# Bucket codes of queries and keys copied apart, the query codes stored in the order of the score tiles

**Trace summary.** One profiled execution on the slowest core, in us unless ns is written; L12 is line 12 of the kernel. 1 busy time (PEld: TensorE's weight loads), 2 busy tenths in 40 slices (PEclk: granted clock), 3 DMA queues, 4 the chain that ended last, 5 costly groups with the idle time before them and its releaser, 6 DMA issues.

```text
span 686.7 us, 12380 instructions
## 1 busy us (share of the span) xinstructions
PE 658.4 (96%) x3719; PEld 580.1 (84%) x3719; DVE 484.8 (71%) x1003; ACT 347.7 (51%) x775; POOL 344.9 (50%) x319
## 2 busy tenths in 40 slices
PE   6899999999999999999999997999999989999997
PEld 3788788888888897999889986899889778898896
DVE  5999999999999974534645588655555896556534
ACT  3788888888888983411344342522233523232210
POOL 4987778887555514000001044665568765666530
PEclk9999999999999999999999999999999999999999
DMA  7543434454333002000000011121111123112002
GB/s 250 182 124 116 135 120 142 144 154 124 92 92 93 24 2 85 0 1 1 1 0 1 1 62 61 48 76 63 61 61 62 62 94 122 62 66 94 25 0 93
DMA packets 18709, 51.41 MB, mean 75 GB/s; under 512 B 2481, under 2 KB 4657, under 8 KB 18673
## 3 DMA queue, kind: packets, MB, share of 16 engines
q1 hardware_dynamic: 17328, 45.45, 20.1%
q0 software_dynamic: 1344, 5.51, 2.6%
HBM read 47.75 MB, written 3.19 MB: 74 GB/s over the span
## 4 chain that ended last, share of the span: by engine, by line
PE 65%; DVE 15%; issue 15%; DVEq 1%; ACT 1%; ACTq 0%
PE bank L578 19%; PE bank L580 18%; PE bank L579 18%; DVE PTl L1224 6%; DVE negated L1204 3%; PE bank L628 3%; PE bank L640 1%; PE bank L642 1%; DVE Q L1177 1%; PE bank L597 1%; PE bank L596 1%; PE bank L651 1%; DVE BL L1334 1%; PE bank L695 1%; DVE den L1230 0%
## 5 line engine op out<-in xcount | busy, mean ns | idle before, releaser
L956 ACT ACTIVATE Pe<-bank,neg_max 128x768 f32<-128x768 f32 x96 | 87.1, 907 | 29.6 <-DVE negated L1204 29.2
L1204 DVE TENSOR_SCALAR_CACHE_REDUCE negated<-bank 128x768 bf16<-128x768 f32 x96 | 91.5, 954 | 12.9 <-PE bank L597 9.5
L1224 DVE TENSOR_TENSOR PTl<-bank,PTh 128x384 fp32r<-128x384 f32 x192 | 97.5, 548 | 2.3 <-ACT PTh L951 1.8
L628 PE MATMUL bank<-cst,Pe 128*128 128x128 f32 x576 | 85.6, 280 | 8.8 <-DVE PTl L1224 8.6
L951 ACT ACTIVATE PTh<-bank 128x384 fp32r<-128x384 f32 x192 | 86.3, 494 | 7.6 <-PE bank L628 7.5
L628 PEld LDWEIGHTS bank<-cst,Pe 128*128 128x128 f32 x576 | 64.3, 140 | 26.3 <-DVE PTl L1224 14.0
L578 PE MATMUL bank<-BH,W1H 128*128 128x384 f32 x224 | 76.1, 340 | 7.9 <-DVE U4s L1365 3.8
L578 PE MATMUL bank<-W2H,Hh 128*128 128x512 f32 x192 | 75.9, 395 | 2.3 <-issue 1.2
L579 PE MATMUL bank<-W2L,Hh 128*128 128x512 f32 x192 | 75.9, 395 | 0.0
L580 PE MATMUL bank<-W2H,Hl 128*128 128x512 f32 x192 | 75.6, 394 | 0.0
L580 PE MATMUL bank<-BH,W1L 128*128 128x384 f32 x224 | 75.4, 336 | 0.0
(11 more groups left out here) (152 smaller groups left out, 1572.0 us busy)
## 6 DMA issues: line engine op xcount, KB each, us to landing
w_pair<-w_ch SPq DMA_DIRECT2D x16, 1024.0 KB, 4.9
q_raw<-qqT SPq DMA_DIRECT2D x16, 384.0 KB, 5.1
k_raw<-kkT SPq DMA_DIRECT2D x16, 384.0 KB, 5.6
qk_raw<-qkT SPq DMA_DIRECT2D x15, 384.0 KB, 3.2
v_raw<-v SPq DMA_DIRECT2D x16, 192.0 KB, 4.6
out<-X SPq DMA_DIRECT2D x12, 256.0 KB, 2.1
rows<-code_rows SPq DMA_DIRECT2D x15, 192.0 KB, 4.6
w_raw<-w_spT POOLq DMA_DIRECT2D x6, 384.0 KB, 3.5
```

Of the source, the lines that this page charges most:

```text
L628: last = nc.tensor.transpose(bank[:, PT_BANK + j, r * P:(r + 1) * P], Pe[n % 2][:, k * P:(k + 1) * P], ident)
L956: nc.scalar.activation(Pe[n % 2][:, :].rearrange("p (c n) -> p c n", c=2), bank[:, 2 * (n % 2):2 * (n % 2) + 2, 0:C], ACT.Exp, bias=neg_ma ...
L1204: nc.vector.tensor_scalar(halves(negated[:, :]), bank[:, 2 * (n % 2):2 * (n % 2) + 2, 0:C], -SCALE, 3.0e38, ALU.mult, ALU.min, accum_out=n ...
L1224: nc.vector.tensor_tensor(PTl[m][part], bank[:, PT_BANK + j, 0:C].rearrange("p (k q) -> p k q", k=HC), f32(PTh[m][part]), ALU.subtract).th ...
```

**Starting point.**

| what | value |
|---|---|
| time, median of 3 runs (lowest to highest) | 690.5 us (690.43 to 690.56) |
| the profiled execution: time, span | 689.21 us, 686.7 us |
| busy of the span: TensorE matmul, VectorE, ScalarE, GpSimd | 96%, 71%, 51%, 50% |
| end of attention, about | 257 us |
| one head in its middle | 15.10 us |

**Computes.**

```python
# q, k, v: 2 x 8 heads x 768 tokens x 64;  proj: 64 x 6
q_bits = (einsum('bhsd,dk->bhsk', q, proj) > 0)
k_bits = (einsum('bhsd,dk->bhsk', k, proj) > 0)
q_bucket = sum(q_bits * 2 ** arange(6), axis=-1)          # 0..63
k_bucket = sum(k_bits * 2 ** arange(6), axis=-1)
mask = q_bucket[:, :, :, None] == k_bucket[:, :, None, :]
scores = where(mask, q @ k.T / 8, -1e9)
attn = softmax(scores)
out = attn @ v
# then a gated layer with a 768 x 768 spatial product, and a 512 -> 2048 -> 512 layer, both in float32
```

**Patch.** The code matmul becomes two: queries to PSUM partitions 0 to 3, keys to partitions 32 to 35. VectorE copies the query codes and, while copying, puts them in tile order (within each group g by tile t, then by p). ScalarE copies the key codes, behind its high parts of the tile n % 6 == 2. `code_rows` becomes all queries, then all keys, written by two DMAs, each with a semaphore wait of its own. Both one-hots then read 768 neighbouring codes; the query one-hot takes them in runs of 32. ScalarE's loop runs one trip less, with that trip written out behind it, since the last one copies no codes.

```diff
...
             def spread_row(hh, s, more):
-                sp.wait_ge(buckets, hh)
-                sp.dma_start(code_rows[bass.ds(hh, 1), :].rearrange("a (p n) -> p (a n)", p=2 * G),
-                             codes[s][0:2 * G, :]).then_inc(row_out, 16)
+                for a, made in enumerate((q_coded, k_coded)):
+                    sp.wait_ge(made, hh)
+                    sp.dma_start(code_rows[bass.ds(hh, 1), a * S:(a + 1) * S].rearrange("b (g n) -> g (b n)", g=G),
+                                 codes[s][a * QUAD:a * QUAD + G, :]).then_inc(row_out, 16)
                 if more:
                     load_qk(hh + 1)
-                sp.wait_ge(row_out, ROW_START + 16 * hh)
+                sp.wait_ge(row_out, ROW_START + 32 * hh)
...
             def bucket_codes(hh, s):
                 pe.wait_ge(bits_made, hh + 1)
-                nc.tensor.matmul(bank[0:2 * G, MISC, CODES_AT:CODES_AT + W], place[:, :], bits[s][:, :],
-                                 start=True, stop=True).then_inc(codes_mm, 1)
+                for a in range(2):
+                    last = nc.tensor.matmul(bank[a * QUAD:a * QUAD + G, MISC, CODES_AT:CODES_AT + W],
+                                            place[:, :].rearrange("p (g a) -> p a g", a=2)[:, a], bits[s][:, :],
+                                            start=True, stop=True)
+                last.then_inc(codes_mm, 1)
...
                         if n % T == HC and hashed:
-                            pe.wait_ge(buckets, hh0 + n // T + 2)
+                            pe.wait_ge(q_coded, hh0 + n // T + 2)
+                            pe.wait_ge(k_coded, hh0 + n // T + 2)
...
+            def copy_k_codes(n, s):
+                act.wait_ge(codes_mm, n)
+                nc.scalar.activation(codes[s][QUAD:QUAD + G, :], bank[QUAD:QUAD + G, MISC, CODES_AT:CODES_AT + W],
+                                     ACT.Copy).then_inc(k_coded, 1)
...
+                    if first and n == 1:
+                        copy_k_codes(2, 0)
+                    elif hashed and n % T == 2:
+                        act.wait_ge(row_out, ROW_START + 32 * (hh0 + n // T))
+                        passed(act)
+                        copy_k_codes(hh0 + n // T + 2, (n // T) % 2)
...
             act.sem_inc(first_split, 1)
+            copy_k_codes(1, 1)
             exps(0, 0)
...
             def q_one_hot(hh, s):
-                q = rows[s][D:P, :].rearrange("j (g a n) -> j a g n", g=G, a=2)[:, 0]
...
                 nc.vector.tensor_scalar(Q2[s][D:P, :].rearrange("j (t g p) -> j t g p", t=T, g=G),
-                                        q.rearrange("j g (p t) -> j t g p", t=T), own[D:P, :], 3.0e38,
+                                        rows[s][D:P, 0:S].rearrange("j (g t p) -> j t g p", t=T, g=G), own[D:P, :], 3.0e38,
                                         ALU.not_equal, ALU.min, accum_out=differ_least[D:P, :]).then_inc(coded, 1)
             def k_one_hot(hh, s):
-                k = rows[s][D:P, :].rearrange("j (g a n) -> j a g n", g=G, a=2)[:, 1]
-                nc.vector.tensor_scalar(KL[s][D:P, :].rearrange("j (g n) -> j g n", g=G), k, own[D:P, :],
+                nc.vector.tensor_scalar(KL[s][D:P, :], rows[s][D:P, S:2 * S], own[D:P, :],
                                         UNMATCHED, ALU.is_equal, ALU.mult).then_inc(coded, 1)
...
-            def copy_codes(n, s):
+            def copy_q_codes(n, s):
                 dve.wait_ge(codes_mm, n)
-                nc.vector.tensor_copy(codes[s][0:2 * G, :],
-                                      bank[0:2 * G, MISC, CODES_AT:CODES_AT + W]).then_inc(buckets, 1)
+                nc.vector.tensor_copy(codes[s][0:G, :].rearrange("g (t p) -> g t p", t=T),
+                                      bank[0:G, MISC, CODES_AT:CODES_AT + W].rearrange("g (p t) -> g t p", t=T)).then_inc(q_coded, 1)
```

26 lines of the change are left out of this document (15 added, 11 removed).

**Predicted.** VectorE's work between the scores and the low parts was taken to stretch each middle head; eleven of 15 heads saving 0.276 us give 3.0 us, everything else hidden, so 690.5 becomes 687.5 us, range 686.4 to 690.2.

**Outcome.** Change in run time: -0.53%.

The changed kernel takes **686.47 us**, the median of six runs (685.6 to 688.2), and the kernel before 690.48 (688.89 to 690.88, six runs beside it). The ratio is 0.9947, with a 95% interval of 0.9931 to 0.9963: faster by 0.5%, 4.0 us. The forecast was 687.5, with 686.4 to 690.2 as its range.

What follows compares the result with a forecast made beforehand.

Steps and rivals of the forecast that it cites:

- The ring through VectorE: Middle head: TensorE about 5.1 us, then VectorE about 10 us to the next transposes; time taken from VectorE shortens the head.
- The query one-hot: On VectorE: reading neighbouring codes takes it from 1.296 to 1.02 us, saving 0.276 us a head.
- The rival that the step isn't the cost: Query one-hot stays near 1.3 us because of bf16 codes or accumulator; 690.5 us; chance 0.20, including only a small part.
- two elements at a time: Rival: query one-hot saves 0.67 us, partly let through, giving 686.8 us; chance 0.11 shared with early heads gaining.
- The key one-hot and the lock: First four heads: key one-hot ends 0.41 us after GpSimd's `WinL` subtraction, so VectorE's 0.276 us gains nothing there.
- the smaller piece: Six more heads: GpSimd's `WinL` piece ends before the key one-hot starts; nothing lost unless the saving exceeds 0.34 us.
- The code copies: VectorE's 4x192 copy stays 0.32 us, its PSUM step free; ScalarE's about 0.35 us fits in idle time before exponentials.
- Another 0.18 at most: TensorE: bound in us for the second code matmul of 192 columns, within 0.25 to 0.45 us of room.
- No new bound: TensorE's wait for both code copies at its output-block turn comes over a microsecond after ScalarE's copy.
- SyncE: One more DMA issue and wait a head move the code read-back 0.4 to 0.6 us, hidden by 0.96 us of room.
- The sum: Over attention: four query one-hots gain nothing, eleven gain 0.276 us each, 3.0 us in all; everything else is hidden.
- early heads that gain too: Rival: GpSimd's chain moves earlier, all 15 heads gain 0.276 us, 686.4 us; chance 0.11 shared with two at a time.

Runs made afterwards that it cites:

- split only: Changed kernel, but query codes keep natural order and the query one-hot reads every sixth code again: 690.45 us, ratio 1.0003.
- The order-only kernel: Kernel before, with all eight code rows copied into tile order by one copy, so the key one-hot takes the step: 691.64 us, ratio 1.0019.
- the kernel without accumulator: Changed kernel with the query one-hot's accumulator output removed and its minimum replaced by a multiplication by one: 690.63 us, ratio 1.0001.
- the second: Profile of the changed kernel run again without further edits, beside the kernel before: 686.68 us, ratio 0.9940.

**Why the prediction was right.**

- **What bounds the head.** The ring through VectorE held: 0.284 us off the query one-hot made a middle head 0.30 us shorter, and taking the step back in (split only) made it 15.1 again. TensorE's wait before the transposes shrank by 0.11 us and not by all of its 0.26, so TensorE was no new bound. The 15.51 us that the prediction gives for an early head were the width of a window; from start to start these heads took 15.43, 15.54 and 15.87 us, and 15.43, 15.54 and 15.84 after.
- **The query one-hot.** 1.020 was taken from the row of the first head's version, 1.012 was measured; the saving is 0.284 in place of 0.276. The order-only kernel shows that it is the read alone. The rival that the step isn't the cost is out. The other, two elements at a time, is out for the operation as it stands, and the kernel without accumulator shows what the step can't give: in the form with accumulator and minimum it takes 1.01 us, in the plain form 0.62. Which of the two holds it wasn't separated. The rule of the Trainium skill that was quoted for that rival ("VectorE: DVE Perf Modes", "What auto-detection actually checks") agrees with the plain form, 0.62 us in either place, and not with the form that has an accumulator. The Trainium skill ("Vector Engine (DVE) Microarchitecture Reference", section on measured stream behaviour) gives some 0.65 cycle for each hopping element, from which 0.52 us was estimated; this case's trace doesn't agree, it shows 0.284 us over 768 elements, 0.37 ns each. The page measured streams of 4-byte elements, and the codes here have two bytes.
- **The key one-hot and the lock.** The first four grew from 0.78, 0.97, 1.05 and 1.40 us to 0.96, 1.26, 1.35 and 1.68, 0.18 to 0.30 each, and their heads kept their length; with the subtraction shortened the loss was gone in both kernels. In the six heads with the smaller piece nothing was lost, as forecast, and as close as forecast: the key one-hot ended 0.44 us after GpSimd. The Trainium skill ("Advanced Engine Details and Errata", "VectorE Performance Modes") says that GpSimd and VectorE's two-port operations block each other at a shared port; the 1.68 us beside GpSimd's 2.38, and the 0.62 without it, agree.
- **The code copies.** ScalarE's took 0.32 us (0.35 forecast), with 0.30 us idle behind it before the exponentials. VectorE's took 0.319 us over 4x192 with its step of six words in PSUM, as before: nothing, as forecast.
- **TensorE.** "Another 0.18 at most" for the second code matmul was too careful: it cost nothing.
- **The turn.** "No new bound" was true, but the prediction gave only ScalarE's side of it; that VectorE's copy kept its length and its place is what made it true. VectorE's own copy ends 0.12 us before the turn starts, as it did before; the kernel with both copies on VectorE shows that this place has no room at all.
- **SyncE.** The read-back goes out 0.46 us later relative to the first write (1.89 against 1.43), within the 0.4 to 0.6; VectorE never waits for it in the middle of attention. At the first one-hot it waits 0.35 us, 0.22 before. That one-hot starts 0.61 us later (20.63 against 20.02), but VectorE's first work behind the load of constants starts 0.74 us later too (6.02 against 5.28), so no cost of the second write can be read from it.
- **The sum.** 3.0 us were forecast. Attention became 3.05 us shorter in the first profile and 2.5 in the second, and the difference between these two is the clock in the first head; behind it both are 3.0 to 3.1 us shorter, heads 2 to 4 giving nothing. The medians moved by 4.0. A part of that lies outside attention: time less span is 1.9 us in each run of the changed kernel, and 1.9 to 2.6 in those of the kernel before, 0.3 more on average. Among executions with a granted clock of 1.00 the median span is 687.4 us before (12 runs) and 683.85 after (4 runs), 3.55 less. What makes the half microsecond between 3.0 and 3.55, and why the time around the span differs, stays open. It may be no more than scatter, since the spans of one kernel at that clock spread over 1.6 us. The measured 686.47 lies 1.0 below the forecast and just above the lower end of the range, 686.4, which stood for early heads that gain too. They didn't, so that the time is still inside the range is luck.

**What to carry to other kernels.**

When several engines are busy for nearly all of a stage, look for a like stretch without the suspected work (here the last head): it tells which of them sets the length. Lay data out for the instruction on that path by a copy that exists anyway, keep other readers of the data in their own order, and see who waits for that copy. An instruction that another engine can hold has no length of its own: before it is moved or made faster, list what that engine runs at the old and at the new place, since that decided more here (4.7 us) than the change itself (4.0 us).

**What the runs showed of the chip.**

- A plain VectorE comparison between SBUF operands (64x768, neighbours) was held while GpSimd worked, as long as GpSimd's instructions followed one another without a gap: it ended 0.41 to 0.44 us after the last of them, 2.0 us in all for one of 0.62, and GpSimd's own subtraction grew from 1.84 to 2.02 us. The same comparison with a minimum and an accumulator output took 1.011 to 1.016 us in all 15 heads of each kernel that reads neighbours, also where GpSimd worked beside it: it wasn't held.
- A step in the read had two prices: 0.284 us over 768 bf16 codes, 0.37 ns each, in the operation with an accumulator at a step of 12 bytes; 0.932 - 0.621 = 0.31 us for as many in the plain form at a step of 64 bytes. In PSUM a step of six words cost nothing: VectorE's copy of 4x192 codes took 0.32 us with it, as the one of 8x192 did without.
- Two code matmuls of 4 rows and 192 columns into different groups of PSUM partitions took 0.18 us together, as one of 8 rows did.
